# GpSimd waits for VectorE's token mixes ahead of the low halves of the gated weights

## What was changed

The opening's GpSimd program gets one more wait ahead of `weight_lo`: until VectorE has finished all mixes of the first step whose slot is at most one after the present slot, which are those that `mix_prev` has prepared up to here. `mix_ready` counts the finished mixes and starts from a credit of `2 * CT` = 8. `MIX_PREV_LEAD` is 1.

```diff
@@ -631,6 +631,7 @@
                     if piece == "mix":
                         mixes(slot)
                     if piece == "split" and slot - 1 in SPLIT_SLOTS:
+                        pool.wait_ge(mix_ready, 2 * CT + sum(at <= slot + MIX_PREV_LEAD for at in FIRST_MIX))
                         weight_lo(SPLIT_SLOTS.index(slot - 1))
 
             def mix_prev(step, m):
```

## The program it belongs to

```python
def _moe_ref(x, mu_k, mu_r, w_k, w_v, w_r):
    x_prev = np.concatenate([np.zeros((B, 1, D)), x[:, :-1, :]], axis=1)
    xk = mu_k * x + (1.0 - mu_k) * x_prev
    xr = mu_r * x + (1.0 - mu_r) * x_prev
    k = np.maximum(xk @ w_k, 0.0)
    v = k * k @ w_v
    r = 1.0 / (1.0 + np.exp(-(xr @ w_r)))
    return r * v
```

## Where the time went without the edit

| what | before |
|---|---|
| time, median of 3 (lowest, highest) | 922.5 us (920.48, 924.72) |
| span of the profiled execution, beside its own time | 920.5 us, 920.48 us |
| TensorE (PE) busy | 875.0 us, 95% of the span |
| weight loads (PEld) | 769.7 us, 84% |
| VectorE (DVE) | 515.2 us, 56% |
| ScalarE (ACT) | 377.8 us, 41% |
| GpSimd (POOL) | 396.7 us, 43% |
| granted TensorE clock, mean of the span | 0.987 |

### Its profile

The page is one execution under the profiler, slowest core; times in us unless marked ns, Lnnn a source line. Parts: engine busy times, 40 slices in busy tenths (PEclk is TensorE's granted clock), DMA queues, the critical chain, the costliest instruction groups (busy, mean ns, idle before and its releaser), DMA issues.

```text
span 920.5 us, 16464 instructions
## 1 busy us (share of the span) xinstructions
PE 875.0 (95%) x5797; PEld 769.7 (84%) x5797; DVE 515.2 (56%) x1193; ACT 377.8 (41%) x950; POOL 396.7 (43%) x684
## 2 busy tenths in 40 slices
PE   5876889999999999999999999999999999999998
PEld 4665678888899988998899997888888888888898
DVE  3667577878878788788766754124322422242232
ACT  2575576557565675656634442121111112111111
POOL 4575888766967769677755615400000000000000
PEclk9997799999999999999999999999999999999999
DMA  4661212141131320413013114100110020010010
GB/s 103 196 182 39 64 42 52 28 104 40 45 100 27 86 58 20 98 46 87 1 46 154 46 53 163 51 1 1 46 52 1 23 75 1 1 47 1 1 46 24
DMA packets 79968, 51.74 MB, mean 56 GB/s; under 512 B 60240, under 2 KB 69072, under 8 KB 79888
## 3 DMA queue, kind: packets, MB, share of 16 engines
q1 hardware_dynamic: 79888, 50.70, 19.0%
HBM read 41.17 MB, written 9.51 MB: 55 GB/s over the span
## 4 chain that ended last, share of the span: by engine, by line
PE 76%; issue 7%; POOL 7%; DVE 5%; ACT 4%; DMA 1%; SPq 1%; DVEq 0%; POOLq 0%; ACTq 0%
PE psum L174 57%; PE psum L782 6%; PE psum L738 4%; PE psum L753 3%; POOL sq L661 2%; ACT z L970 2%; POOL v_hl L584 1%; PE psum L719 1%; DVE p_t L1174 1%; DVE z L1156 1%; POOL z L598 1%; PE psum L763 1%; POOL k_lo L665 1%; PE psum L849 1%; PE psum L836 1%
## 5 line engine op out<-in xcount | busy, mean ns | idle before, releaser
L1314 DVE SCALAR_TENSOR_TENSOR hid_lo<-psum,hid_hi 128x512 fp32r<-128x512 f32 (+1 forms) x60 | 38.3, 638 | 154.5 <-ACT hid_hi L1081 154.5
L1081 ACT ACTIVATE hid_hi<-psum 128x512 fp32r<-128x512 f32 (+1 forms) x60 | 33.3, 555 | 201.5 <-PE psum L174 201.5
L598 POOL TENSOR_SCALAR z<-cum_k,cum_qp 128x128 f32<-128x128 f32 (+4 forms) x160 | 92.5, 587 | 47.5 <-DMA cum_k<-cum_scratch 34.7
L970 ACT ACTIVATE z<-z,z_min 128x128 f32<-128x128 f32 (+4 forms) x160 | 95.0, 596 | 36.2 <-DVE z_min L1156 36.0
L174 PE MATMUL psum<-u_hi,c_hi 128*128 128x512 f32 (+1 forms) x240 | 90.3, 376 | 0.0
L174 PE MATMUL psum<-hid_hi,c_hi 128*128 128x512 f32 (+1 forms) x240 | 90.0, 375 | 0.0
L174 PE MATMUL psum<-hid_hi,c_lo 128*128 128x512 f32 (+1 forms) x240 | 88.6, 369 | 0.0
L174 PE MATMUL psum<-u_hi,c_lo 128*128 128x512 f32 (+1 forms) x240 | 88.6, 369 | 0.0
L174 PE MATMUL psum<-hid_lo,c_hi 128*128 128x512 f32 (+1 forms) x240 | 88.6, 369 | 0.0
L174 PE MATMUL psum<-u_lo,c_hi 128*128 128x512 f32 (+1 forms) x240 | 88.6, 369 | 0.0
L1156 DVE CUSTOM_DVE_ANT_0 z<-psum,z 128x128 f32<-128x128 f32 (+4 forms) x160 | 70.5, 478 | 24.8 <-PE psum L738 18.1
(11 more groups left out here) (131 smaller groups left out, 2171.9 us busy)
## 6 DMA issues: line engine op xcount, KB each, us to landing
cum_k<-cum_scratch SPq DMA_DIRECT2D x32, 288.0 KB, 3.6
q_raw<-in_q SPq DMA_DIRECT2D x32, 144.0 KB, 2.6
k_raw<-in_k SPq DMA_DIRECT2D x32, 144.0 KB, 3.0
mixed_scratch<-gate SPq DMA_DIRECT2D x32, 144.0 KB, 1.8
x_t<-mixed_scratch SPq DMA_DIRECT2D x8, 576.0 KB, 4.6
out<-o_sb SPq DMA_DIRECT2D x18, 256.0 KB, 2.0
v_raw<-in_v SPq DMA_DIRECT2D x32, 128.0 KB, 2.3
c_raw<-in_moe_w_ch SPq DMA_DIRECT2D x4, 768.0 KB, 6.5
```

Source lines behind the costliest of these rows:

```text
L598: done = nc.gpsimd.tensor_scalar(z_view(h, i), cum_k[0:r, h, 0:n], -1.0, cum_qp[0:r, i, h:h + 1], ALU.mult, ALU.add)
L970: nc.scalar.activation(w, w, ACT.Exp, bias=z_min[0:SIZE[i], h, i:i + 1], scale=-1.0, accum_out=z_sum[0:SIZE[i], p % 2, i, h:h + 1]).then_i ...
L1081: nc.scalar.activation(hid[f % 3][0][:, 0, 0:WIDTH[j]], s_bank[f % 2][:, 0:WIDTH[j]], ACT.Relu)\
L1314: nc.vector.scalar_tensor_tensor(lo, s_bank[f % 2][:, 0:WIDTH[j]], 0.0, hi.bitcast(F32), ALU.max, ALU.subtract).then_inc(hid_lo, 1)
```

## Forecast, written ahead of the run

The prediction took the opening as bound by a chain hopping between engines, its gains or losses reaching the end unchanged. Its terms, -3.2 - 4 + 1 + 2 = -4.2, gave 918 us, range 909 to 926 us.

## On the chip

Faster: a run takes 0.54% less time than it did.

| | before | after |
|---|---|---|
| time, median of 9 (lowest, highest), same chip | 925.19 us (920.48, 928.24) | 919.9 us (917.96, 923.17) |
| ratio after to before, 95% interval | | 0.9946 (0.9926 to 0.9966) |
| span of the profiled execution | 920.5 us | 917.9 us |
| VectorE busy | 515.2 us | 506.4 us |
| granted TensorE clock, mean of the span | 0.987 | 0.988 |

The change makes the kernel faster by 0.54%, 5.3 us between the medians. The spans of the two profiled executions differ by less, 2.6 us. In the table ahead of the prediction the span of 920.5 us stands beside a time of 920.48 us. That can hardly be the same execution: wherever time and span of one execution are on record, the time is 1.95 to 2.07 us longer, so the span of 920.5 us goes with about 922.5 us.

A forecast was written before the change was run, and what follows sets the result against it.

The forecast's parts named there:

- Its mechanism: In the opening near 70 us GpSimd waits until both VectorE mixes are through, so the weights VectorE splits next come 3.2 us earlier.
- gains and costs: Opening: gains of 3.2 us from earlier weights and 4 us of clock; costs of 1 and 2 us from GpSimd's waits.
- VectorE was kept out until the subtraction wk_lo ended: Opening, from 69.58 us: two mixes take 5.38 us and end when GpSimd's wk_lo does, near 74.2 us.
- GpSimd would stand still about 1 us while the pair goes through: Opening: with the wait, GpSimd stands still from about 70.6 us until both mixes are through, about 71.7 us.
- VectorE's next work would come 3.2 us earlier: Opening, after the pair of mixes: the weights VectorE splits next come some 3.2 us earlier.
- most of the half clock: TensorE in the opening, two slices of 23 us at clock 0.7: some 14 us withheld, most of it to go, 4 us.
- the first wait would put 1 us on the chain: Wr_lo at 41.87 us stands 3.5 us, delaying bias, inverses and value halves; about 1 us reaches the chain.
- the last two waits would cost about 2 us: End of the opening: they delay xm_lo at 134.17 us, already late for TensorE, by about 2 us.
- the sixth mix would be no longer held: Middle of the opening: the sixth mix comes 1 us later against its neighbours, but is no longer held.
- The way to a slower kernel that it named: GpSimd's delays pause TensorE and lower the clock: about 925 us, 928 us with one more half-clock stretch; chance of slower 0.16.

## Review

### Why the prediction was right

The prediction said 918 us, 4.2 us below before, within 909 to 926 us; measured were 919.9 us and 5.3 us below the same chip's runs of before. Its mechanism held. That the sum came so near is partly luck: gains and costs were both put too low, and the errors cancel.

The main cause, shown: VectorE's token mix, which adds two operands in the on-chip memory, is kept out while GpSimd subtracts the low halves of values and weights one after the other, and the waits of the middle let it in. In the kernel before, the third and fourth mix took 5.38 us where one alone takes 0.52; with the change the pair takes 1.42. With all of the change's waits but the one between the value halves and the subtraction for the weight behind them, the pair took 3.14 us and the ratio to before was 0.9988 (0.9968 to 1.0008), no gain. With that one wait alone the ratio was 0.994, as good as the whole change's 0.9946. And with GpSimd filling zeros for the same time in place of the subtractions for two of the three weights, without any wait, the pair took 1.34 us and the kernel 913.19 us, ratio 0.9858.

Point by point; the stretches are those of the opening in the profiled executions, from VectorE's scaling of one pair of heads to that of the next:

- That VectorE was kept out until the subtraction wk_lo ended, near 74.2 us: right for the first mix of the pair, which took 4.95 us and ended at 74.5 us. The second came behind it, so the pair ended at 74.96 us.
- That GpSimd would stand still about 1 us while the pair goes through, and that VectorE's next work would come 3.2 us earlier: the pair became 4.0 us shorter (5.38 - 1.42), and GpSimd did not stand still. Once a wait stood behind the value halves, VectorE got in between two of their pieces; they took 2.40 us for 1.97, and the mixes were done when GpSimd came to the wait.
- That most of the half clock, put at 14 us of full clock withheld, would go, worth 4 us: half right. The clock did not fall at 73 us any more (1.00 from 73 to 76 us, for 0.51), and the stretch around the pair fell from 29.2 to 22.4 us, 2.9 us more than the mixes gave. The next stretch fell by 2.2 us. But the clock fell at other places instead, so its mean over the span is 0.987 and 0.988: withheld are some 12 and 11 us, an estimate from these means. Part of this is not the change's doing: from 38 to 40 us, ahead of its first wait, the clock stood at 0.72 in the trace after and at 1.00 before.
- That the first wait would put 1 us on the chain: too little. The first stretch grew by 2.4 us. The wait kept GpSimd idle for 3.55 us, as computed; what the sum left out is that TensorE paused behind it (0.73 us of work from 46 to 48 us) and that its clock then fell to 0.73 from 48 to 51 us. It fell there in all three traces with this wait and in none of the five without.
- That the last two waits would cost about 2 us: too little in this trace, where the last stretch grew by 4.1. The two waits kept GpSimd idle for 2.08 and 1.06 us. TensorE's wait for xm_lo, the low half of a mix, grew by 1.4 us, and TensorE ran at half clock after it. These are TensorE's first matmuls behind that wait, before and after:

```profile
135.02 0.40 PE L174 MATMUL psum<-xm_hi,wr_hi 128*128 128x288 f32 x1 [1.33 <-POOL xm_lo L652]
```

```profile
130.89 0.40 PE L174 MATMUL psum<-xm_hi,wr_hi 128*128 128x288 f32 x1 [2.77 <-POOL xm_lo L653]
```

- How much of that half clock the two waits cause is open: it also came, shorter, in two of the five traces without them. Taking these three waits away together gave 915.66 us, ratio 0.9901 (0.9869 to 0.9932).
- That the sixth mix would be no longer held: held less, 1.65 us for 1.99, in value halves instead of a weight's subtraction. What the prediction missed is that the other waits of the middle can be a guard. With the wait ahead of the pair alone, a sixth mix took 6.35 us in the slowest of nine executions, 922.92 us, where the fastest took 914.47; no other execution of that kernel has a trace.
- The way to a slower kernel that it named, new pauses that bring the clock down, is real but smaller than the gain: it is what the first stretch shows, and in part the last.

The four stretches changed by -6.9 - 2.2 + 2.4 + 4.1 = -2.6 us. In the prediction's terms the gains are 9.1 us for 7.2 forecast, the costs 6.5 for 3. Between the medians of nine runs each the difference is 5.3 us: the profiled execution of before, with its span of 920.5 us, lies below the median of its nine.

What stays open in part: the third stretch is 25.7 us after and 21.9 with zeros in place of the subtractions. After, TensorE has 0.98 us of work from 97 to 100 us, and its clock is 0.60 and 0.50 in the two windows of 3 us behind it; with zeros it has 1.98 us or more in each window of 3 us from 91 to 103, at 1.00. How much is the pause and how much the clock, no run here takes apart.

### What to carry to other kernels

Look at the spread of one operation's durations: a VectorE operation that takes 0.5 us here and 5 us there, and ends just after a GpSimd operation, may be held by it, and the page hides that, since the time counts as busy. A wait that makes the less urgent engine stand back can pay, but only where the two would meet: of this change's waits the middle ones bring the gain, and the outer ones, which stop GpSimd where the mix would have passed anyway, seem to give part of it back (ratio 0.9946 with them, 0.9901 without, the intervals just overlapping). Where GpSimd only writes, no wait was needed: beside a memset the mix took 0.52 us.

### What the runs showed of the hardware

A held mix need not be let in at the end of the GpSimd operation that it met: one waited through four subtractions, 6.35 us, and in the kernel before the first of the pair waited through value halves, wr_lo and wk_lo. Both ended 0.3 to 0.4 us after the last of them. The value halves are four operations without a wait between them. In the two traces where a subtraction stood ready behind them, no mix of the pair got in between them, and they took 1.97 and 1.98 us; in all six where a wait or memsets came next, the pair got in, and they took 2.40 or 2.41 us. Why what stands behind them matters, no run here shows.

Not only mixes are held, and not every operation is. In the trace after, VectorE's addition to z_sum, which reads one operand, took 0.84 us beside wr_lo (at 66.08 us) and 0.16 us at 42.29 us. The scaling of x_all, whose second operand lies in the matmuls' result memory (psum), took 0.56 us beside the same wr_lo (at 65.61 us), as it did elsewhere (0.56 us at 41.82 us).

The Trainium skill's page SBUF — State Buffer, section "Who interferes with whom", says that "A DVE instruction with two SBUF inputs contends with a GpSimd instruction that reads SBUF", not with one that only writes it. The traces agree: 5.38 us for two mixes beside subtractions, 0.52 us for one beside a memset. The Trainium skill's page SBUF — State Buffer, section "SBUF: two separate sides", says that whichever of the two starts first has the shared ports for the whole instruction, and the other is blocked. The traces go further: here a mix waited through four instructions, 6.35 us.
